# Attention ahead of an MLP and a mixture of experts: loads moved in SyncE's program, key sums and mean sums moved by one unit, ten products of zeros added

**Profile.** One profiled execution on the slowest core, in us unless ns is written; L12 is line 12 of the kernel. 1 busy time (PEld: TensorE's weight loads), 2 busy tenths in 40 slices (PEclk: granted clock), 3 DMA queues, 4 the chain that ended last, 5 costly groups with the idle time before them and its releaser, 6 DMA issues.

```text
span 592.2 us, 10442 instructions
## 1 busy us (share of the span) xinstructions
PE 539.6 (91%) x3285; PEld 446.5 (75%) x3286; DVE 258.6 (44%) x559; ACT 258.8 (44%) x561; POOL 97.0 (16%) x193
## 2 busy tenths in 40 slices
PE   3898989999999999999999996069999999999994
PEld 3777878888888888888888885057888887888883
DVE  4675865545432234323124326648122238852211
ACT  1776875556443324334333335046222247752211
POOL 3447690000000000200000200310121111122001
PEclk9998999999999999999999999568999999999998
DMA  8553633333100002100000420399311119810100
GB/s 266 170 157 119 184 93 110 90 90 107 37 0 1 0 2 50 23 0 1 0 1 1 121 94 1 74 322 394 103 53 37 49 46 329 291 36 23 35 18 23
DMA packets 23685, 52.54 MB, mean 89 GB/s; under 512 B 3551, under 2 KB 3759, under 8 KB 23648
## 3 DMA queue, kind: packets, MB, share of 16 engines
q1 hardware_dynamic: 20576, 44.91, 23.8%
q0 software_dynamic: 3072, 7.15, 3.8%
HBM read 44.71 MB, written 7.14 MB: 88 GB/s over the span
## 4 chain that ended last, share of the span: by engine, by line
PE 80%; DVE 5%; ACT 5%; DMA 4%; issue 3%; SPq 1%; POOL 0%; POOLq 0%; DVEq 0%; ACTq 0%
PE bank L575 75%; ACT bank L844 2%; PE bank L766 2%; DMA stage<-in_w_in 1%; DMA estage<-in_w 1%; PE bank L747 1%; DMA qd<-in_q 1%; ACT wexp L837 1%; PE bank L690 1%; PE bank L608 1%; DVE maxr L1032 1%; DVE wexp L1019 1%; DMA xg<-x_rows,gidx 1%; ACT vW L855 1%; DVE probn L1051 0%
## 5 line engine op out<-in xcount | busy, mean ns | idle before, releaser
L575 PE MATMUL bank<-x_hl,win_hi 128*128 128x512 f32 x384 | 118.4, 390 | 0.0
L1204 DVE SCALAR_TENSOR_TENSOR hexp<-hexp,bank 128x512 f32<-128x512 f32 x48 | 33.0, 687 | 142.7 <-ACT hexp L931 142.7
L575 PEld LDWEIGHTS bank<-x_hl,win_hi 128*128 128x128 f32 x384 | 71.9, 188 | 14.9
L929 ACT ACTIVATE hexp<-bank 128x512 f32<-128x512 f32 x48 | 28.7, 597 | 123.4 <-PE bank L575 123.4
L575 PE MATMUL bank<-wexp,xs_hi 128*128 (+1 forms) x240 | 78.8, 410 | 3.3 <-DVE xs_lo L1019 1.4
L575 PE MATMUL bank<-wout_hi,g_hi 128*128 128x512 f32 x192 | 76.1, 396 | 0.7 <-DVE g_lo L1019 0.7
L575 PE MATMUL bank<-wout_hi,g_lo 128*128 128x512 f32 x192 | 74.8, 390 | 0.0
L575 PE MATMUL bank<-wout_lo,g_hi 128*128 128x512 f32 x192 | 74.8, 390 | 0.0
L575 PE MATMUL bank<-x_hl,win_lo 128*128 128x512 f32 x192 | 74.8, 389 | 0.0
L575 PE MATMUL bank<-wexp,hs_hi 128*128 x240 | 58.5, 396 | 1.7 <-ACT hs_hi L837 1.7
L575 PEld LDWEIGHTS bank<-wexp,xs_hi 128*128 128x128 f32 x240 | 46.7, 196 | 15.8 <-issue 3.0
(11 more groups left out here) (153 smaller groups left out, 782.3 us busy)
## 6 DMA issues: line engine op xcount, KB each, us to landing
estage<-in_w SPq DMA_DIRECT2D x40, 512.0 KB, 6.2
vW<-in_v SPq DMA_DIRECT2D x24, 192.0 KB, 4.8
stage<-in_w_in SPq DMA_DIRECT2D x16, 256.0 KB, 2.8
stage<-in_w_out SPq DMA_DIRECT2D x16, 256.0 KB, 2.6
kT<-in_k SPq DMA_DIRECT2D x8, 400.0 KB, 6.1
x_rows<-xrow SPq DMA_DIRECT2D x3, 1026.0 KB
qd<-in_q SPq DMA_DIRECT2D x8, 384.0 KB, 6.8
vW<-vW SPq DMA_DIRECT2D x4, 240.0 KB
```

What stands on the lines that cost most here:

```text
L575: return pe.matmul(o, l, r, start=start, stop=stop, skip_group_check=True)
L929: act.activation(hexp[:, F % 2, :], HB[F % 2][:, :], ACT.Relu, scale=-1.0).then_inc(h_neg, 1)
L1204: dve.scalar_tensor_tensor(out=hexp[:, F % 2, :], in0=hexp[:, F % 2, :], scalar=-1.0, in1=HB[F % 2][:, :], op0=ALU.add, op1=ALU.max).then_ ...
```

**Old kernel.**

- median of 3 runs: 593.6 us (593.09 to 593.93)
- the profiled execution: its own time, its span: 594.02 us, 592.2 us
- TensorE, busy share of the span: 91%
- VectorE, ScalarE, GpSimd: 44%, 44%, 16%
- 50 to 60 us: granted TensorE clock: 0.83 (1.00 in the other stretches of 10 us up to 130 us)
- 40 to 50 us: DMA busy share: 0.89, 289 GB/s
- SyncE's stops in `share_means` (L333): 4, 45.2 us in all
- TensorE without gaps from: 87.46 us on, in the chain of waits

**Computes.**

```python
k_sum = k.reshape(B, H, nb, 32, D).max(axis=3)      # "key sums": one row for each block of 32 keys
v_sum = v.reshape(B, H, nb, 32, D).mean(axis=3)     # "mean sums"
scores_l = scale * q @ k.T                          # kept only where |i - j| < 16
scores_s = scale * q @ k_sum.T + np.log(32)
a = softmax(concat([masked scores_l, scores_s]))
attn = a @ concat([v, v_sum])
x = attn as 1536 rows of 512
x = elu(x @ w_in) @ w_out                           # 512 -> 2048 -> 512
out = top-1 mixture of experts of x                 # 512 -> 1024 -> 512 in the chosen expert
```

**Change tried.** In SyncE's program two loads of values go ahead of the first stop, one load of queries goes behind two loads of keys, and one load of queries goes ahead of the third stop. The key sums move one or two units earlier. The mean sums of phases 1, 2 and 3 move one unit later; those of phase 0 stay. VectorE zeroes a tile at the start, and TensorE multiplies it by itself ten times, into a bank that the mean sums overwrite later.

```diff
-        KSUM_AT = {3: (0, 2), 4: (0, 3), 9: (1, 0), 10: (1, 1), 14: (1, 2), 15: (1, 3)}
-        MEANS_AT = {2: 0, 7: 1, 13: 2, 19: 3}
+        KSUM_AT = {2: (0, 2), 3: (0, 3), 7: (1, 0), 8: (1, 1), 13: (1, 2), 14: (1, 3)}
+        MEANS_AT = {2: 0, 8: 1, 14: 2, 20: 3}
+        WARM = 10
...
             load_q(1, 0)
+            load_v(UPP)
+            load_v(UPP + 1)
             share_means(0)
-            for u in range(UPP, 2 * UPP):
+            for u in range(UPP + 2, 2 * UPP):
                 load_v(u)
-            load_q(1, 1)
             load_k(1, 0)
             load_k(1, 1)
+            load_q(1, 1)
             load_q(2, 0)
             share_means(1)
...
             for c in range(2):
                 load_w(c)
+            load_q(3, 0)
             share_means(2)
-            load_q(3, 0)
...
+            def warm():
+                pe.wait_ge(warm_zero, 1)
+                for n in range(WARM):
+                    mm(VM[0:COLS, 0:COLS], probn[:, 0, 0, :], probn[:, 0, 0, :], True, True)
+
+            warm()
             for i in range(UNITS + 3):
                 if i < UNITS:
                     scores(i)
...
             dve.memset(cum_bf[:, :, :], 0.0).then_inc(cum_init, 1)
+            dve.memset(probn[:, 0, 0, :], 0.0).then_inc(warm_zero, 1)
             dve.memset(ones8[:, :], 1.0)
```

More of the change, by code:

```diff
@@ L273, in build_kernel @@
             tb guess_step guess_ready again_hi again_lo table_ready idx_in gi_first gi_ready oi_ready wsplit_hi wsplit_lo xs_psum xs_high
-            xs_ready eh_done relu_act relu_dve et_psum hs_high hs_ready y_sb slot_done scale_ready cum_init""".split()
+            xs_ready eh_done relu_act relu_dve et_psum hs_high hs_ready y_sb slot_done scale_ready cum_init warm_zero""".split()
         (consts, cst_in, bf_in, k_copied, kq_ready, q_zero, ksum_done, ksum_ready, vm_done, vm_sb,
@@ L280, in build_kernel @@
          xs_psum, xs_high, xs_ready, eh_done, relu_act, relu_dve, et_psum, hs_high, hs_ready, y_sb, slot_done,
-         scale_ready, cum_init) = (sem(n) for n in names)
+         scale_ready, cum_init, warm_zero) = (sem(n) for n in names)
         k_in = [[sem(f"k_in{b}{p}") for p in range(PAIRS)] for b in range(B)]
```

**Forecast.** Attention, the first 87 us, was taken to set the end, TensorE being gapless behind it. A stop 0.6 us sooner and a 1.3 us loss from the third mean sums gave +0.7 us: 594.3 us, range 591.6 to 597.0.

**Effect.** Run time went up by 0.98%.

The changed kernel takes 600.07 us (median of 6 runs, 597.44 to 602.56); the kernel before took 593.76 us in 6 runs beside it (593.09 to 597.03). The ratio is 1.0098, 95% interval 1.0072 to 1.0125: slower, about 6 us. The profiled execution took 599.75 us, its span is 598.0 us, against 594.02 and 592.2 us before.

The account below looks back on a forecast made before the run.

Parts of the forecast that it names:

- the net sum: Attention stage: -0.6 us at SyncE's stop and a 1.3 us loss from the third mean sums give +0.7 us.
- The weight chunk as the hole to watch: ScalarE idles 4.85 us ahead of unit 12 until the first MLP weight chunk lands, called attention's largest hole.
- The chunk lands 14.4 us after the stop: First MLP weight chunk, queued behind SyncE's stop for the second phase's mean sums: stop ended 36.88, chunk landed about 51.3.
- the -0.6 us forecast: Shift of SyncE's stop for the second phase's mean sums: +2.5 - 2.0 - 0.8 - 0.3 us.
- 2.0 us by the higher clock: Kernel start: products of zeros bring the higher clock before unit 0, shrinking three units of scores, 2.0 us gained.
- The wait for GpSimd at unit 6: Attention, unit 6: earlier key sums remove a 0.82 us wait, counted as 0.8 us gained at the stop.
- The wait inside the second mean sums: Second phase's mean sums: 0.3 us of waiting goes, counted as a gain at the stop.
- The third mean sums out of the hole: Moved to unit 14, they run after ScalarE's wait for the chunk instead of hidden inside it, 1.3 us lost.
- The forecast of no change: Whole kernel: 594.3 us, no measurable change; within 0.2% given 0.36, faster 0.29, slower 0.35.

**Why the prediction was wrong.**

The main cause of the measured loss is the mean sums' move by one unit. With them alone put back, the changed kernel stood at 1.0016 of the kernel before (0.9991 to 1.0040); with them alone moved, the kernel before went to 1.0149 (1.0113 to 1.0185). The loads, the key sums and the products of zeros made no difference clear of noise. Phase 2's move alone cost 0.79%, phase 1's and phase 3's about 0.3% each, these two only just clear of zero (both intervals begin at 1.0002).

- **The step that failed** is the net sum, "+0.7 us", which priced the move only at SyncE's stop and at the place of the third mean sums among TensorE's products. It never asked who reads the mean sums. TensorE's values of the phase's first unit need ScalarE's copy, and those of the other five units need the transfer that spreads it. In the kernel before the copy was 1.36 to 1.99 us early, by phase, and the transfer's reader came 4.44 to 5.29 us behind its issue, where it takes about 4.07 us. A move by about 2.5 us used up both. The changed kernel's TensorE stands 0.99 and 1.69 us in phase 2, and 0.98 and 1.54 us in phase 3, all in the chain of waits, and its clock fell to a mean of 0.83 from 60 to 70 us, where it had been 1.00. From the weight chunk's landing to the end of attention the changed kernel took 4.73 us longer: 1.40 between the exponentials of units 13 and 15, where the moved mean sums run; 2.11 between units 15 and 18, with phase 2's stops; 1.22 behind unit 18, with phase 3's. The middle part is not the stops' alone: with the mean sums put back, 1.35 us were lost there without a stop. The numbers for the step were in the trace of the kernel before, where the first phase's transfer, issued at 19.54 us, was followed by its reader at 23.77, 4.23 us later and after a wait of 0.41 us.
- **The weight chunk as the hole to watch** was right, and it hid something: with phase 1's mean sums alone moved, stops of 0.99 and 1.66 us appeared, and attention ended at 87.37 us, against 87.46. Behind the chunk such stops are not hidden: with phase 3's mean sums alone moved, stops of 1.15 and 1.49 us came, and the stretch that holds them took 1.25 us longer.
- **"The chunk lands 14.4 us after the stop"** was one execution read as a rule. The other seven profiles gave 13.0 us (the changed kernel) to 13.7 us. The stop did move, by +1.35 us instead of the -0.6 forecast (without the 2.0 us for the higher clock that sum is +1.4), and the chunk came at 51.22 us, against 51.33, because it took 6.92 us from issue to landing instead of 8.41. That it came out even was luck.
- **"2.0 us by the higher clock"** did not come. The products of zeros ran from 1.79 to 5.60 us, TensorE then waited 3.54 us for GpSimd, and units 0 and 1 took 1.90 us for their scores, as before; unit 2 took 1.73.
- **The wait for GpSimd at unit 6** went as forecast (0.82 us to none), but unit 6's exponentials started only 0.28 us sooner (29.65, from 29.93). The wait inside the second mean sums, counted at 0.3 us, went too (0.35 to none).
- **The third mean sums out of the hole, 1.3 us**: this was right, about in size too. ScalarE waited 1.89 us behind them, and from unit 13's exponentials to unit 15's it took 6.99 us, from 5.59: 1.40 us more (1.32 with phase 2's mean sums alone moved).

The forecast of no change was thus a balance of terms around the chunk. The chunk came out even by luck, the third mean sums cost about what was counted, and the rest of the loss lay behind the chunk, most of it in a dependency that was not in the sum.

**What to carry to other kernels.**

Before a producer is moved later, list its readers and measure each one's slack in the trace: the end of the copy to the reader's start, and for a transfer the time from issue to the reader's start against what it needs. Here 1.36 us for the copy and 0.37 us for the transfer (phase 1; up to 1.99 and about 1.2 us in the others) stood against a move of 2.5 us. A long wait hides what lies ahead of it and nothing behind it, so the same stop can be free in one phase and cost time in the next. And an end time in a single trace holds the scatter of everything ahead of it: here stretches between two marks, such as unit 18's exponentials and the end of attention, told the phases apart, and the ends did not.

**What the hardware showed beside it.**

The start differs from execution to execution of the same instructions. In five profiles whose first units are the same program, without the products of zeros, unit 2's exponentials began at 18.01, 18.47, 19.15, 19.33 and 19.54 us. In two of them, unit 1's scores took 1.51 us and unit 2's 1.05 (the earliest), and 1.90 and 1.90 (the latest): the higher clock came sooner in one than in the other. With the products of zeros the same moment came at 17.83, 18.21 and 19.28 us, so their effect can't be told from the scatter. In one of those three unit 0's scores took 1.15 us and unit 1's again 1.90: the clock had risen and fallen back. The Trainium skill (TensorE: Matmul & The Clock Gate, section What's actually happening) states that the number of slow products at a kernel's start differs between runs of one kernel; these profiles agree. The windows view says 1.00 for 10 to 20 us of the kernel before, although three units ran there or just ahead of it at 1.90 us each. At a kernel's start the products' own durations are the better witness.

A small operation of VectorE can wait for GpSimd. In the changed kernel the scaling of four maxima, 0.17 us elsewhere, took 1.09 us:

```profile
63.76 1.26 POOL L491 TENSOR_TENSOR x_hl<-xT,x_hl 128x512 fp32r<-128x512 f32 x1 [1.51 <-ACT x_hl L846]
...
63.96 1.09 DVE L1046 TENSOR_SCALAR nmax<-maxr 128x4 f32<-128x4 f32 x1
...
65.09 0.34 ACT L853 ACTIVATE bank<-bank,nmax 128x120 f32<-128x120 f32 x1 [0.87 <-DVE nmax L1046]
```

It ends at 65.05 us, when GpSimd's operation ends (65.02), and ScalarE idled 0.87 us for it. The Trainium skill (SBUF — State Buffer, section Who interferes with whom) states that such VectorE operations can share a port with GpSimd and that the later one then waits for the whole of the other; the row agrees. In the kernel with the mean sums put back such a scaling took 1.10 us twice, each time ending within 0.02 us of GpSimd's operation.
